# Two-head attention pairs and a SoLU MLP: a fifth first-layer tile ahead, moves and small operations in another order, and the first pair's row maxima turned by TensorE

## What was changed

For the MLP, `up` of tile 4 also comes before `down` of tile 0, and from then on `up` of tile t+5 follows `down` of tile t. ScalarE does `exp_h(1)` and `ln_high(0)` before `add_eps` of the last pair; VectorE's, SyncE's and GpSimd's calls are reordered around the start of the MLP. From tile 6 on, the front half of a tile's work (`h_max` to `move_l`) runs four tiles ahead in place of three, and the last tile's 12 DMAs are split, nine on SyncE's queue and three on ScalarE's. `up` of tile 0 is spread over steps 1 to 3 of the last pair in place of 0 to 2.
For the first pair alone, the early rows of maxima no longer go by transpose and DMA: five products of a column of maxima with the unit matrix put them into PSUM, and three ScalarE copies put them into `KB`. VectorE takes all nine maxima of that pair in one row, GpSimd takes over two subtractions, and eight filler products are gone.

```diff
-AHEAD = 4
+AHEAD = 5
+CLOSE = 6
-FIRST_MAXIMA = [([], []), ([], []), ([], [0]), ([1], [2]), ([3], [4]), ([5], []), ([6], []), ([7], []), ([8], [])]
-SPARE = 4
-WARM_START, WARM_ROW, WARM_SCORE = 24, 1, 8
+FIRST_MAXIMA = [([], []), ([], []), ([], []), ([], [0]), ([1], [2]), ([3], [4]), ([5], []), ([6], [7]), ([8], [])]
+SPARE = 3
+WARM_START, WARM_ROW = 24, 1
...
+        def fronts(t):
+            tiles = [t + 3] if t < CLOSE else [t + 3, t + 4] if t == CLOSE else [t + 4]
+            return [tile for tile in tiles if tile < TILES]
...
 # SyncE
             move_l(0)
-            inverse_out(PAIRS - 2)
             sums(PAIRS - 1)
             move_o(PAIRS - 1)
+            inverse_out(PAIRS - 2)
+            move_l(1)
             inverse_in(PAIRS - 2)
-            move_l(1)
+            move_l(2)
             inverse_out(PAIRS - 1)
-            move_l(2)
-            inverse_in(PAIRS - 1)
...
 # GpSimd, first pair: low_queries(0, 0), and low_keys(1, 1) between the two halves of rotate(2)
+            nc.gpsimd.tensor_tensor(KB[0][own(0), 1, 0:S], x_of(0)[own(0), 1, :], QK[0][own(0), 0, 0:S].bitcast(F32),
+                                    ALU.subtract).then_inc(low_q_done[0], 1)
...
 # ScalarE, first pair
-            act.wait_ge(turned[0], 1)
-            for j in range(1, BOTH):
-                nc.scalar.dma_start(KB[0][D:D + 1, 1, j * P:(j + 1) * P].bitcast(F32)
...
+            act.wait_ge(first_rows, BOTH)
+            nc.scalar.activation(KB[0][D:D + 1, 1, 0:MAIN], ps[0:1, 2, 0:MAIN], ACT.Copy).then_inc(first_rows_set, 1)
+            act.wait_ge(first_rows, BOTH + 1)
+            nc.scalar.activation(KB[0][D:D + 1, 1, MAIN:S], ps[0:1, 3, 0:TAIL], ACT.Copy).then_inc(first_rows_set, 1)
+            nc.scalar.activation(KB[0][0:1, 1, S + TAIL:S + 2 * TAIL], ps[0:1, 3, TAIL:P], ACT.Copy)\
+              .then_inc(first_rows_set, 1)
...
 # ScalarE, start and end of the MLP
             w_high(PAIRS - 1)
-            add_eps(PAIRS - 1)
             exp_h(1)
             ln_high(0)
+            add_eps(PAIRS - 1)
             exp_h(2)
...
+                if t == TILES - 4:
+                    act.wait_ge(l_turned, TILES)
+                    act.wait_ge(l_lo_done, TILES - 2)
+                    for to in range(GROUPS - 1):
+                        last = (TILES - 1) % 2
+                        nc.scalar.dma_start(blocks(ln_T[last], to, GROUPS - 1), blocks(turned_l[last], GROUPS - 1, to))\
+                          .then_inc(l_moved[last], 16)
...
 # VectorE, start of the MLP
             h_max(0)
-            w_low(PAIRS - 2)
             norm(0)
             split_x(2)
             scale(0)
             turn_l(0)
             invert(PAIRS - 2)
+            w_low(PAIRS - 2)
             w_low(PAIRS - 1)
             h_max(1)
             split_x(3)
             norm(1)
-            scale(1)
-            invert(PAIRS - 1)
-            turn_l(1)
-            ln_low(0)
             h_max(2)
             split_x(4)
+            scale(1)
+            turn_l(1)
             norm(2)
+            ln_low(0)
             scale(2)
             turn_l(2)
+            invert(PAIRS - 1)
...
 # TensorE
+            def first_row(j):
+                pe.wait_ge(max_taken, j + 1)
+                to = score_ps[0:1, 0, j * P:j * P + P] if j < BOTH else score_ps[0:1, 1, 0:P]
+                nc.tensor.matmul(to, nm[0][:, j:j + 1].bitcast(F32), ident[:, :], start=True, stop=True)\
+                  .then_inc(first_rows, 1)
...
-            for i in range(STEPS - 1):
+            for i in range(3):
                 row_scores(0, i)
                 keep_warm(WARM_ROW)
-            keep_warm(WARM_SCORE)
+            for j in range(BOTH):
+                first_row(j)
+                row_scores(0, j + 3)
+                keep_warm(WARM_ROW)
+            first_row(BOTH)
+            row_scores(0, STEPS - 2)
...
             for t in range(TILES):
                 for i in range(DOWNS):
                     down(t, i)
-                for tile in later(t):
+                if t + AHEAD < TILES:
                     for i in range(UPS):
-                        up(tile, i)
+                        up(t + AHEAD, i)
```

More of the change, by code:

```diff
@@ L107, in attention_then_mlp @@
         first_keys = sem("first_keys")
+        first_rows = sem("first_rows")
+        first_rows_set = sem("first_rows_set")
         first_hi_k = [sem(f"first_hi_k_{h}") for h in "ab"]
@@ L180, in uses, with early @@
             return n // 2 + 1
+        def early(n):
+            return (uses(n) - (1 if n % 2 == 0 else 0)) * EARLY * 16
         def own(a):
@@ L217, in max_slot @@
             return max_ps[0], k
-        def later(t):
-            last = TILES - 1 - AHEAD
-            return [] if t >= last else [t + AHEAD, t + AHEAD + 1] if t == last - 1 else [t + AHEAD]
+        def fronts(t):
+            tiles = [t + 3] if t < CLOSE else [t + 3, t + 4] if t == CLOSE else [t + 4]
+            return [tile for tile in tiles if tile < TILES]
         block = ctx.enter_context(nc.Block())
@@ L252, in move_l @@
                     sp.wait_ge(l_lo_done, t - 1)
-                for of in range(GROUPS):
+                for of in range(GROUPS - 1 if t == TILES - 1 else GROUPS):
                     for to in range(GROUPS):
@@ L270, in rows_of_a @@
                 done = rows_early[m % 2]
-                sp.wait_ge(turned[0], m + 1)
-                for j in range(1 if m == 0 else BOTH):
+                sp.wait_ge(turned[0], m)
+                for j in range(BOTH):
                     row_part(m, 0, D, main_col(0, j), j, 4, done)
@@ L316, in _ @@
             sp.wait_ge(kb_ones[0], 2)
-            rows_of_a(0)
             rows_of_b(0)
@@ L350, in _ @@
                 sp.dma_start(out_d[t * P:(t + 1) * P, :], y[t % 2][:, :]).then_inc(stored[t % 2], 16)
-                if t + 3 < TILES:
-                    move_l(t + 3)
+                for tile in fronts(t):
+                    move_l(tile)
+                if t == 1:
+                    inverse_in(PAIRS - 1)
             for a in range(2):
@@ L429, in _ @@
             pool.wait_ge(low_k_done[1], 1)
+            pool.wait_ge(low_q_done[0], 1)
             rotate(1)
             pool.wait_ge(x_third, 16)
-            pool.wait_ge(low_q_done[1], 1)
-            rotate(2)
+            pool.wait_ge(low_k_done[0], 2)
+            times_rope(2, 1, keys_done)
+            pool.wait_ge(keys_done, 2)
+            at = COLS[1]
+            pool.wait_ge(hi_done[1], 3)
+            nc.gpsimd.tensor_tensor(QK[1][other(1), 1, at:at + S], x_of(1)[own(1), 3, :],
+                                    QK[1][own(1), 1, at:at + S].bitcast(F32), ALU.subtract).then_inc(low_k_done[1], 1)
+            pool.wait_ge(low_k_done[1], 2)
+            times_rope(2, 0, queries_done)
             for n in range(1, PAIRS):
@@ L445, in _ @@
                 stay(t)
-                if t == 1:
+                if t == 3:
                     divide(PAIRS - 2)
-                if t == 4:
+                if t == 6:
                     divide(PAIRS - 1)
@@ L545, in _ @@
             act.wait_ge(kb_ones[0], 2)
-            act.wait_ge(turned[0], 1)
-            for j in range(1, BOTH):
-                nc.scalar.dma_start(KB[0][D:D + 1, 1, j * P:(j + 1) * P].bitcast(F32)
-                                    .rearrange("o (p f) -> o p f", f=TURN),
-                                    nm_row[0][j:j + 3 * TURN + 1:TURN, :]).then_inc(rows_early[0], 16)
+            act.wait_ge(first_rows, BOTH)
[4 more added lines that the diff above has]
+              .then_inc(first_rows_set, 1)
             for n in range(PAIRS):
@@ L556, in _ @@
                     if n == 0:
-                        if s == 0:
+                        if s == 2:
                             high(1, 0)
-                        if s == 1:
+                        if s == 3:
                             second_queries(1, 0)
-                        if s == 2:
                             high(1, 1)
-                        if s == 3:
+                        if s == 4:
                             second_queries(1, 1)
-                        if s == 4:
+                        if s == 6:
                             copy_keys(1, 0)
-                        if s == 8:
+                        if s == 7:
                             copy_keys(1, 1)
@@ L578, in _ @@
                             copy_keys(n + 1, 0)
-                        if s == 4:
+                        if s == (6 if n == PAIRS - 1 else 4):
                             add_eps(n - 1)
+                        if s == (7 if n == PAIRS - 1 else 4):
                             w_high(n - 1)
@@ L583, in _ @@
                         take_o(n, 0)
-                    if s == 3 and n == PAIRS - 1:
+                    if s == BOTH and n == PAIRS - 1:
                         exp_h(0)
-                    if s == 6 and n + 2 < PAIRS:
+                    if s == (7 if n == 0 else 6) and n + 2 < PAIRS:
                         high(n + 2, 0)
```

(88 more changed lines are left out.)

## What the kernel has to compute

```python
def attention(q, k, v):                      # (4, 8, 576, 64) each
    q, k = rotate(q), rotate(k)
    s = q @ k.T / sqrt(64)
    p = exp(s - max(s, -1))
    return (p / (sum(p, -1) + 1e-9)) @ v

def mlp(x, w_in, w_out, g_ln):               # x (2304, 512), w_in (512, 1024), w_out (1024, 512)
    h = x @ w_in
    e = exp(h - max(h, -1))
    solu = h * e / (sum(e, -1) + 1e-9)
    ln = (solu - mean(solu)) / sqrt(var(solu) + 1e-6) * g_ln
    return ln @ w_out
```

## Baseline

| | |
|---|---|
| median of 3 runs | 515.94 us (515.07 to 518.05) |
| profiled execution, its own time | 518.07 us |
| span of the profile | 516.3 us |
| TensorE matmul (PE) busy | 493.2 us, 96% |
| VectorE (DVE) busy | 367.3 us, 71% |
| ScalarE (ACT) busy | 251.6 us, 49% |
| GpSimd (POOL) busy | 163.7 us, 32% |
| chain that ended last | PE 81%, DVE 8%, queue of SyncE (SPq) 5%, issue 3%, DMA 2% |
| mean granted TensorE clock | 0.983 |

### Its profile

The page is one execution under the profiler, slowest core; times in us unless marked ns, Lnnn a source line. Parts: engine busy times, 40 slices in busy tenths (PEclk is TensorE's granted clock), DMA queues, the critical chain, the costliest instruction groups (busy, mean ns, idle before and its releaser), DMA issues.

```text
span 516.3 us, 7560 instructions
## 1 busy us (share of the span) xinstructions
PE 493.2 (96%) x2544; PEld 414.9 (80%) x2544; DVE 367.3 (71%) x568; ACT 251.6 (49%) x377; POOL 163.7 (32%) x160
## 2 busy tenths in 40 slices
PE   7799999999999999999999997869999999999985
PEld 7688888888888888888887876758888888888764
DVE  6967766776678667866785165998878888787830
ACT  4257776777677767777774431132223222223211
POOL 7702154325532553145311120423332223232210
PEclk9899999999999999999999999889999999999998
DMA  8025453544354545443612212233322223222231
GB/s 331 16 47 146 135 160 93 175 127 159 94 156 148 159 103 174 125 153 95 181 42 57 66 19 59 35 83 66 73 57 60 59 58 79 54 58 60 51 71 57
DMA packets 101110, 50.87 MB, mean 99 GB/s; under 512 B 90320, under 2 KB 90320, under 8 KB 99152
## 3 DMA queue, kind: packets, MB, share of 16 engines
q1 hardware_dynamic: 101048, 50.39, 36.4%
q10 hardware_dynamic: 24, 0.00, 0.0%
HBM read 33.63 MB, written 4.79 MB: 74 GB/s over the span
## 4 chain that ended last, share of the span: by engine, by line
PE 81%; DVE 8%; SPq 5%; issue 3%; DMA 2%; ACT 1%; POOL 1%; DVEq 0%; POOLq 0%; ACTq 0%
PE ps L913 23%; PE ps L880 16%; PE ps L940 15%; PE ps L926 15%; PE ps L853 8%; SPq L256 4%; PE ps L895 3%; DVE nm L648 1%; DMA X<-x_in 1%; DVE stats L704 1%; DVE oe L734 1%; DVE X L699 1%; DVE KB L637 1%; DVE X L610 1%; POOL V L390 0%
## 5 line engine op out<-in xcount | busy, mean ns | idle before, releaser
L648 DVE TENSOR_REDUCE nm<-ps 128x1 fp32r<-128x576 f32 x144 | 108.4, 757 | 69.7 <-PE ps L853 67.7
L913 PE MATMUL ps<-p_main,V 128*128 128x288 f32 x512 | 146.6, 410 | 0.4 <-DVE nm L648 0.4
L361 POOL TENSOR_TENSOR X<-X,rope 128x1152 f32<-128x1152 f32 x28 | 73.5, 2645 | 131.7 <-DVE w_lo L665 109.6
L502 ACT ACTIVATE p_main<-ps 128x576 f32<-128x576 f32 x128 | 83.4, 651 | 63.3 <-PE ps L880 61.0
L940 PE MATMUL ps<-w_hi,QK 128*128 128x512 f32 x288 | 95.6, 404 | 12.8 <-DVE QK L692 12.8
L913 PEld LDWEIGHTS ps<-p_main,V 128*128 128x128 f32 x512 | 91.2, 192 | 15.1 <-issue 0.7
L880 PE MATMUL ps<-QK 128*128 128x288 f32 x320 | 96.7, 383 | 1.4 <-DMA KB<-nm_row 1.2
L926 PE MATMUL ps<-w_hi,KB 128*128 128x512 f32 x288 | 91.5, 390 | 0.7 <-DVE KB L678 0.7
L940 PEld LDWEIGHTS ps<-w_hi,QK 128*128 128x128 f32 x288 | 56.3, 195 | 27.0 <-DVE QK L692 10.3
L880 PEld LDWEIGHTS ps<-QK 128*128 128x128 f32 x320 | 58.3, 191 | 21.7 <-issue 6.1
L853 PE MATMUL ps<-QK 128*128 128x288 f32 x320 | 67.9, 302 | 3.1 <-POOL QK L371 1.6
(11 more groups left out here) (67 smaller groups left out, 535.4 us busy)
## 6 DMA issues: line engine op xcount, KB each, us to landing
X<-x_in SPq DMA_DIRECT2D x14, 1152.0 KB, 5.1
V<-oe SPq DMA_DIRECT2D x216, 32.0 KB, 1.9
V<-v_in SPq DMA_DIRECT2D x32, 160.0 KB, 2.8
out<-X SPq DMA_DIRECT2D x18, 256.0 KB, 2.3
w_raw<-w_in SPq DMA_DIRECT2D x16, 256.0 KB, 3.1
xT<-oe SPq DMA_DIRECT2D x16, 144.0 KB, 2.4
inv<-inv_rows SPq DMA_DIRECT2D x16, 144.0 KB, 3.0
xT<-oe SPq DMA_DIRECT2D x16, 128.0 KB, 2.3
```

Of the source, the lines that this page charges most:

```text
L361: nc.gpsimd.tensor_tensor(x, x, rope[:, :, :], ALU.mult).then_inc(done, 1)
L502: nc.scalar.activation(dst[:, :].rearrange("p (b c) -> p b c", b=2), score_ps[:, :, 0:HALF], ACT.Exp, scale=SCALE).then_inc(exp_done, 1)
L648: nc.vector.tensor_reduce(nm[g][:, at:at + 1], src[:, :, 0:HALF], AX_XY, ALU.max, negate=True)\
L913: ins = nc.tensor.matmul(o_ps[a][:, half, 0:HALF], v, p[:, half * HALF:(half + 1) * HALF], start=(k == 0), stop=(k == 9))
```

## On the chip

Change in run time: -3.9%.

| | before | changed |
|---|---|---|
| median of 4 runs | 517.0 us (515.07 to 518.22) | 497.25 us (495.65 to 499.76) |
| ratio, with 95% interval | | 0.9612 (0.9584 to 0.9639) |
| span of the profile (time of that run) | 516.3 us (518.07) | 493.9 us (495.65) |
| PE busy | 493.2 us | 484.2 us |

The median before is 517.0 us here, since a fourth run joined the three known at the forecast. Its plain median, 497.25 us, lies just inside the range of 497 to 508.

The account below looks back on a forecast made before the run. The prediction took TensorE as the bound, busy for 493.2 of 516.3 us. It summed 515.9 - 7.5 (start of the MLP) - 4.5 (end) - 2 (front) = 501.9 us and predicted 502.0 us, range 497 to 508.

Parts of the forecast that it names:

- The start of the MLP: First second-layer tiles: 8.6 us of holes less about 1 left, nearly 2 us slow clock; VectorE near its limit, so 7.5 us.
- The second hole: Start of the MLP, 338 to 340 us wholly empty: waits put 4.4 us on it; the fifth first-layer tile covers part.
- The end: Last tiles, TensorE almost empty from 504 to 506 us: about 4 us of holes and 2 us slow clock, taken as 4.5.
- the chain of DMAs: End of the kernel: SyncE issues tile 17's DMAs one after another, 0.65 us each; three go to another queue.
- The front: First pair: first score waited until 19.46 us, first product with V until 23.68; earlier rows and maxima gain 2 us.
- near 17: First pair: time in us at which products with the unit matrix and the three copies were to end.
- near 18.5: First pair: time in us at which the ninth maximum was to end.
- the sum: Whole kernel: 515.9 less 7.5 (start of the MLP), 4.5 (end) and 2 (front), giving 501.9 us.
- The middle: Middle stretches of the kernel: stay full of TensorE work and unchanged.
- The two discounts: Start: 8.6 us holes less about 1, nearly 2 slow clock, taken as 7.5; end: about 4 plus 2, taken as 4.5.

## Looking back

### Why the direction was right and the size too small

The kernel became 20 us faster (ratio 0.9612, 95% interval 0.9584 to 0.9639) because TensorE, which bounds it, lost nearly all of its idle time and the half-speed clock that followed: of 13.5 us of waits behind 60 us in the trace of before, none is left. Between the same events of the two traces the start of the MLP gives 12.4 us, the end 6.7 us, the first-layer products of tile 0 one step later 1.0 us, and the stretch between start and end nothing.

- *The start of the MLP was put at 7.5 us, and measured 12.4.* This is the step that failed, and it was a size. The mechanism held: the fifth first-layer tile fills a hole if its operand is there. The trace of before had 8.6 us of idle TensorE there (4.21 and 4.43), and the products of the first two second-layer tiles took 7.2 us each at a clock partly at half speed, against 5.44 us later: 3.5 us for both. That is 12.1 us. The forecast counted the slow clock as nearly 2 us for both, left 1 us of holes, and took another 2 us off since VectorE was near its limit. VectorE was indeed busy for 94% of the time from 310 to 340 us, but TensorE never waited for it. The second hole and the clock behind each, before:

```profile
341.33 0.50 PE L940 MATMUL ps<-w_hi,QK 128*128 128x512 f32 x1 [4.43 <-DVE QK L692]
```

```profile
core 0: us, PE busy (x) PEld busy (x) DVE busy (x) ACT busy (x) POOL busy (x), PEclk, DMA share, GB/s
326.00:328.00 2.00, 2.00 (x6) 1.52 (x6) 2.00 (x3) 0.35 (x2) 1.11 (x1) 0.50 0.34 56
342.00:344.00 2.00, 2.00 (x7) 1.51 (x6) 1.97 (x3) 0.00 (x0) 0.00 (x0) 0.50 0.37 90
```

- *What closed the start.* It took all three parts: the tile ahead, the earlier exponential and the new order of the other engines' calls. In the kernel before, the fifth tile alone gained 2.0 us at this place by the traces, the earlier exponential alone 4.0, both together 6.0 (5.4 on the ratio of the runs). The remaining 6.4 is put down to the new order by subtraction; SyncE's and GpSimd's calls were not put back by themselves, so their share is not shown. Undoing VectorE's part of it alone cost 3.1 us, undoing ScalarE's alone 2.7 us. With the orders kept and the end undone, taking the fifth tile away cost 7.8 us in the medians and 6.0 us at this place by the traces.
- *The end was put at 4.5 us, and measured 6.7.* The holes before the last tiles (0.93, 0.46 and 2.76 us) were read rightly, and so was the chain of DMAs. With the end undone, front halves three tiles ahead and one queue, the kernel took 502.43 us, 5.2 us more than changed, and the trace shows 5.0 us there, 4.2 of them in the same three waits. The other 1.65 us is the slow clock behind the last hole, which the trace of before has and the one with the end undone doesn't. The forecast saw both and took 1.5 us off without a row for it. The split into two queues gives about 1 us of this by the trace (498.24 us with one queue for the last tile's DMAs, not clear of the spread).
- *The front was put at 2 us.* The traces show 2.3, but with the old first pair put back alone the kernel took 497.06 us against 497.25: nothing. The rows by products do bring the first score 1.1 us earlier, though later than forecast: the three copies end at 18.28 and the ninth maximum at 20.18, where "near 17" and "near 18.5" were forecast. What the forecast didn't count is the clock. The old first pair ran at half level from 22 to 26 us, behind two waits of 1.25 and 1.23 us (the row below is from the trace of before); the new one has 1.00 there. But seven of nine traces of kernels with the new first pair and 24 fillers gave most of the gain back (1.4 to 2.2 us in the six without other edits there): TensorE's fillers ended 2.3 to 3.3 us before the first real products, and these then ran at a granted clock of about 0.6 from 12 to 16 us. With 38 fillers in place of 24 the clock stayed at 1.00 and the kernel took 496.01 us (495.56 to 496.44), 1.2 us less, with intervals that touch.

```profile
22.00:24.00 2.00, 1.61 (x7) 1.29 (x6) 1.93 (x5) 0.78 (x2) 2.00 (x2) 0.50 0.00 0
```

- *The first layer of tile 0, moved by one step, was not in the sum.* Its wait of 0.7 us for the split of x was in the waits of before. Put back, it cost 1.0 us, in the trace between the same two events as in the median.
- *The middle was forecast unchanged*, and took 108.80 us from tile 2 to tile 12 in both.

The forecast range reached down to 497; on the ratio the time was 495.9. The two discounts at the start and the end, 2.1 and 1.5 us with no row behind them, were more than the miss of the range. That the front's forecast of 2 us is close to the 2.3 of the traces is luck: it left out the slow clock both of the old first pair and of the new one.

### What to carry to other kernels

Price a hole of the bounding engine by what the trace shows between two of its own events, the slow products behind the hole included, and take a discount only where a row shows what will refill it. Work put ahead fills a hole only when the engines that prepare its operand are reordered with it: of 12.4 us at the start, the tile ahead alone gave 2 by the traces. Depths also have to agree: the same orders with one first-layer tile fewer ahead made a loop between two engines that cost 2.7 us a tile and made the kernel slower than before.

### What was not expected of the hardware

A hole of the same length is followed by a slow clock in one place and not in another. The wait of 2.8 us before the last tile was followed by a granted clock of 0.50 from 506 to 508 us in the kernel before, and by 1.00 with the end undone. With four first-layer tiles ahead in the changed kernel one trace has five waits of 2.45 us: the first was followed by the half level (1.2 GHz), the other four by none.

```profile
414.00:416.00 2.00, 2.00 (x6) 1.53 (x5) 1.83 (x8) 0.00 (x0) 0.18 (x2) 0.50 0.34 57
428.00:430.00 2.00, 2.00 (x11) 1.63 (x10) 2.00 (x4) 1.00 (x2) 1.19 (x3) 1.00 0.21 37
```

Holes of 3.5, 4.2 and 8.0 us at the start of the MLP were all followed by the half level, and those of 0.98, 1.36 and 1.83 us there by none. Yet at the front of the kernel before, two waits of 1.25 and 1.23 us with only 0.8 us of products between them were followed by it. The Trainium skill, "TensorE: Matmul & The Clock Gate", section "HAM oscillation — how this bites in real kernels", says that waits between short bursts let TensorE fall back to its slow level, so that the next burst starts slow; the trace agrees for the long holes. That waits of 2.45 and 2.8 us go either way, and that two short ones in a row can do it, is what the runs here add.

Fillers that end early are worth little. Fourteen traces have 24 fillers at the start, with the old or the new first pair: in the five where TensorE waited 1.5 to 2.24 us between the last filler and the first maxima, the clock stayed at 1.00 from 12 to 16 us, and in the nine where it waited 2.34 to 3.3 us, it fell. With 38 fillers the four runs lay within 0.9 us of each other, where the changed kernel's four spread over 4.1 us; but nine runs of the kernel before, made beside them, also lay within 0.9 us, so that the fillers narrow the spread is not shown.
